# The last block's second product as seven half-size products, with the sums of its weights formed by accumulating DMAs in HBM

**Trace summary.** The page is one execution under the profiler, slowest core; times in us unless marked ns, Lnnn a source line. Parts: engine busy times, 40 slices in busy tenths (PEclk is TensorE's granted clock), DMA queues, the critical chain, the costliest instruction groups (busy, mean ns, idle before and its releaser), DMA issues.

```text
span 712.1 us, 11835 instructions
## 1 busy us (share of the span) xinstructions
PE 704.0 (99%) x4019; PEld 606.4 (85%) x4019; DVE 495.6 (70%) x754; ACT 391.9 (55%) x808; POOL 445.6 (63%) x455
## 2 busy tenths in 40 slices
PE   8999999999999999999999999999999999999998
PEld 6787667676777767999999999999988889998886
DVE  6238787887878786677986779888865548874221
ACT  6316565665656675454454445477754447775333
POOL 5954553453353474996969969788557768853221
PEclk9999999999999999999999999999999999999999
DMA  8647755665665503121002110012212233221202
GB/s 294 188 106 209 186 121 133 164 156 143 164 157 124 110 13 82 60 78 43 15 16 89 61 60 1 31 61 87 75 48 71 75 103 120 74 76 60 72 32 90
DMA packets 41772, 68.50 MB, mean 96 GB/s; under 512 B 10224, under 2 KB 17904, under 8 KB 41712
## 3 DMA queue, kind: packets, MB, share of 16 engines
q1 hardware_dynamic: 36048, 64.81, 31.9%
q10 hardware_dynamic: 5664, 2.93, 1.4%
HBM read 44.07 MB, written 3.19 MB: 66 GB/s over the span
## 4 chain that ended last, share of the span: by engine, by line
PE 95%; DVE 2%; DMA 1%; ACT 1%; issue 1%; SPq 0%
PE ps L1381 21%; PE ps L1383 21%; PE ps L1382 21%; PE ps L1507 9%; PE ps L1493 9%; PE ps L1481 5%; PE ps L1483 4%; PE ps L1450 1%; DMA wo_raw<-in_wo 1%; DVE neg_max L1163 1%; DVE g_lo L1299 1%; PE ps L1467 0%; PE ps L1415 0%; ACT probs L803 0%; PE ps L1421 0%
## 5 line engine op out<-in xcount | busy, mean ns | idle before, releaser
L638 POOL TENSOR_TENSOR b_lo<-stage,b_hi 128x512 fp32r<-128x512 f32 x94 | 111.3, 1185 | 101.9 <-ACT b_hi L886 101.7
L1299 DVE TENSOR_TENSOR g_lo<-gate,g_hi 128x384 fp32r<-128x384 f32 x96 | 83.7, 879 | 64.9 <-ACT g_hi L975 64.8
L1163 DVE TENSOR_REDUCE neg_max<-ps 128x1 f32<-128x768 f32 x96 | 91.2, 952 | 24.2 <-PE ps L1483 24.0
L803 ACT ACTIVATE probs<-ps,neg_max 128x768 f32<-128x768 f32 x96 | 86.7, 903 | 31.5 <-DVE neg_max L1163 30.8
L975 ACT CAST g_hi<-gate 128x384 fp32r<-128x384 f32 x96 | 49.2, 514 | 90.4 <-PE ps L1383 90.4
L1493 PEld LDWEIGHTS ps<-ident,probs 128*128 128x128 f32 x576 | 65.2, 140 | 17.7 <-issue 8.3
L1493 PE MATMUL ps<-ident,probs 128*128 128x128 f32 x576 | 78.1, 277 | 0.0
L1184 DVE TENSOR_TENSOR sum_lo<-sum_raw,sum_hi 128x768 fp32r<-128x768 f32 x64 | 65.5, 1026 | 14.4 <-ACT sum_hi L862 14.1
L595 POOL TENSOR_TENSOR x_lo<-x_raw,x_hi 128x384 fp32r<-128x384 f32 x15 | 15.3, 1018 | 95.8 <-PE ps L1493 70.0
L1224 DVE COPY probs_t<-ps 128x512 f32<-128x512 f32 x96 | 64.0, 682 | 16.1 <-PE ps L1493 15.7
L1383 PE MATMUL ps<-b_hi,g_lo 128*128 128x512 f32 x192 | 74.8, 390 | 0.0
(11 more groups left out here) (129 smaller groups left out, 1846.1 us busy)
## 6 DMA issues: line engine op xcount, KB each, us to landing
stage<-in_wio SPq DMA_DIRECT2D x64, 256.0 KB, 2.6
qk_ops<-qk_split SPq DMA_DIRECT2D x32, 384.0 KB, 5.6
stage<-in_w SPq DMA_DIRECT2D x46, 256.0 KB, 3.1
qk_raw<-in_qk SPq DMA_DIRECT2D x16, 384.0 KB, 4.9
qk_ops<-qk_split SPq DMA_DIRECT2D x32, 192.0 KB, 5.2
v_raw<-in_v SPq DMA_DIRECT2D x16, 192.0 KB, 2.6
recip_all<-recip_rows SPq DMA_DIRECT2D x32, 96.0 KB, 3.0
out<-out_sb ACTq DMA_DIRECT2D x11, 256.0 KB, 2.2
```

The source lines that it names most:

```text
L638: nc.gpsimd.tensor_tensor(b_lo[n % 2][:, cols], stage[n % 2][:, cols], b_hi[n % 2][:, cols].bitcast(F32), ALU.subtract).then_inc(s_lo[half ...
L803: nc.scalar.activation(probs[g % PROBS][:].rearrange("p (a b) -> p a b", a=2), scores[g % 2], ACT.Exp, bias=neg_max[:, g:g + 1], scale=1.0 ...
L1163: nc.vector.tensor_reduce(neg_max[:, g:g + 1], scores[g % 2], AX.XY, ALU.max, negate=True).then_inc(s_max, 1)
L1299: nc.vector.tensor_tensor(g_lo[i][:], hidden(q, c, f)[0][:], g_hi[i][:].bitcast(F32), ALU.subtract).then_inc(s_glo, 1)
```

**Old kernel.**

- Time, median of 3 runs: 714.46 us (713.01 to 716.13)
- Profiled execution, span: 712.1 us
- TensorE busy (matmul / weight load): 704.0 us (99%) / 606.4 us (85%)
- VectorE, ScalarE, GpSimd busy: 495.6, 391.9, 445.6 us
- Chain that ended last: PE 95%, DVE 2%, DMA 1%, ACT 1%
- Granted TensorE clock, mean: 1.000
- HBM read, written: 44.07 MB, 3.19 MB

**Task.**

```python
n_tokens, heads, seq, head_dim, d_model = 1536, 16, 768, 64, 512      # float32 throughout
# 1. clustered attention: a key is seen only by queries of the same cluster
attn = softmax(where(argmax(qn @ cn.T) == argmax(kn @ cn.T), scale * q @ k.T, -1e9)) @ v
x = attn.transpose(0, 2, 1, 3).reshape(1536, 512)
# 2. block 1: d_ff = 1024
h = ((x @ w1) * (x @ w2)) @ w3
x = h @ w_out                                  # w3 @ w_out is folded ahead (w_fold)
# 3. block 2: d_ff = 2048
h = x @ w_in                                   # "wide": 512 -> 2048
g = h * clip(h + 3.0, 0.0, 6.0) / 6.0
out = g @ w_out                                # "narrowing": 2048 -> 512
```

**Modification.**

- Order: both wide stages of block 2 now come one after the other, and one narrowing stage follows for all 1536 tokens.
- The narrowing is done by the seven-product scheme, with the token runs as the two row halves, the two halves of d_ff inside and the output's two column halves: 7 products of 8 steps, each step 6 output tiles by 3 passes of 256 columns. GpSimd forms the sums of the gated tiles (`gated_sum`), ScalarE and VectorE split tiles of 128x768, and combine the seven results (`take_product`, `take_sum`, `merge`).
- The weight sums for block 2 are no longer formed on chip. SyncE copies quarters of the two weight matrices from HBM to HBM (a `w_sum` slice, one quarter of each matrix, is 2.1 MB), GpSimd issues accumulating DMAs on top of them, and the loads of block 2 read the sums from there.
- VectorE, not GpSimd, makes the low parts of the narrowing's weights (`out_block_low`).

```diff
+        w_sum = nc.dram_tensor("w_sum", (5, 2, STEPS, P, QUAD), F32, kind="Internal").ap()
...
+            def copy_sums(into, source):
+                sp.dma_start(w_sum[into], source).then_inc(s_copied, 16)
...
                 spread_recips(u)
+            copy_sums(slice(0, 2), wq[1:3])
+            copy_sums(4, wq[0])
             for n in range(GATE0 + 2, BLOCKS):
+                if n == SECOND_COPY:
+                    sp.wait_ge(s_added, 16)
+                    copy_sums(2, w_sum[0])
+                if n == THIRD_COPY:
+                    sp.wait_ge(s_added, 32)
+                    copy_sums(3, w_sum[2])
+                if n == WIDE_FIRST[2]:
+                    sp.wait_ge(s_added, 48)
                 load_next(n)
...
+            def add_sums(k, into, source):
+                pool.wait_ge(s_copied, 16 * (k + 2))
+                if k:
+                    pool.wait_ge(s_added, 16 * k)
+                nc.gpsimd.dma_start(w_sum[into], source, accum_op=ALU.add, max_dma_last_dim=8192).then_inc(s_added, 16)
...
                     if f < STEPS - 1 or q >= 2:
                         prepare(n)
+                    if q == 0 and f == 1:
+                        add_sums(0, slice(0, 2), wq[0:2])
+                    if q == 1 and f == 4:
+                        add_sums(2, 3, wq[3])
...
+                    if q == 0 and i == 10:
+                        add_sums(1, 2, wq[2])
...
+            def gated_sum(k, f):
+                if k == 6:
+                    pool.wait_ge(s_prod, 4 * PRODUCTS)
+                    pool.wait_ge(s_gsum, f + 1)
+                    ins = nc.gpsimd.tensor_tensor(less_a11[f][:], pair[1][f][:], pair[0][f][:], ALU.subtract)
...
+            def gated_high(i):
...
+                nc.scalar.copy(o_hi[i % OUT_LEAD][:], factor_pair(i)[:]).then_inc(s_ghi, 1)
...
+            def gated_low(i):
+                dve.wait_ge(s_ghi, OUT_STEP0 + i + 1)
+                nc.vector.tensor_tensor(o_lo[i % OUT_LEAD][:], factor_pair(i)[:], o_hi[i % OUT_LEAD][:].bitcast(F32),
+                                        ALU.subtract).then_inc(s_glo, 1)
+
+            def out_block_low(n, half):
+                dve.wait_ge(s_hi[half], n + 1)
...
+                nc.vector.tensor_tensor(b_lo[n % 2][:, cols], stage[n % 2][:, cols], b_hi[n % 2][:, cols].bitcast(F32),
+                                        ALU.subtract).then_inc(s_lo[half], 1)
...
-            def out_tile(q, c, f, i):
-                d = hidden_set(q, c, f)
-                par = (OUT_FIRST[q] + f // 2) % 2
-                cols, half = slice(i * P, (i + 1) * P), halves[f % 2]
-                return three_passes(ps[:, DOWN_BANKS[q][c][i], :], g_hi[d][:, cols], g_lo[d][:, cols],
-                                    b_hi[par][:, half], b_lo[par][:, half], f == 0, f == F2T - 1)
...
+            def out_tile(i, t):
+                f, d, par = i % STEPS, i % OUT_LEAD, (OUT_FIRST + i // 4) % 2
+                bank = OUT_BANKS[i // STEPS % 2][t // 2]
+                rows, cols = slice(t * P, (t + 1) * P), slice(i % 4 * QUAD, (i % 4 + 1) * QUAD)
+                return three_passes(ps[:, bank, t % 2 * QUAD:(t % 2 + 1) * QUAD], o_hi[d][:, rows], o_lo[d][:, rows],
+                                    b_hi[par][:, cols], b_lo[par][:, cols], f == 0 and t % 2 == 0, f == STEPS - 1, True)
```

More of the change, by code:

```diff
@@ L125 @@
 MIXES = 16
+LATE = 2 * STEPS
+OUT_ORDER = (1, 2, 4, 5, 6, 7, 3)
+OUT_STEPS = 7 * STEPS
+OUT_LEAD = 5
+SECOND_COPY, THIRD_COPY = 14, 18
+OUT_BEGIN = {k: STEPS * i for i, k in enumerate(OUT_ORDER)}
+GATED_SUMS = {3 * i // 2 + 1: [(k, f)] for i, (k, f) in enumerate((k, f) for k in (6, 7, 3) for f in range(STEPS))}
 def block_of(n):
@@ L433, in load_next @@
                 for half in range(2):
-                    if kind == "out":
-                        source = wio[2 * of[1] + half][:, halves[1]]
-                    elif of < 2 * STEPS:
+                    sp.wait_ge(s_lo[half], n - 1)
+                    if before == "wide" and g < LATE:
+                        sp.wait_ge(s_sum, 4 * g + 4)
+                    into = stage[n % 2][:, halves[half]]
+                    if kind == "wide" and of < LATE:
                         source = w12[of % STEPS][:, halves[half]]
                     else:
[L439 to L443, removed]
+                        into = into.rearrange("p (k c) -> p k c", k=2)
+                        if kind == "wide":
+                            source = w_sum[3:5, 0, of % STEPS] if half else wq[2:4, 0, of % STEPS]
+                        else:
+                            k, f = OUT_ORDER[of // 2], of % 2 * 4 + 2 * half
+                            source = {1: wq[0], 2: wq[3], 4: w_sum[3], 5: w_sum[0], 6: w_sum[2], 7: w_sum[1], 3: wq[2]}[k][1, f:f + 2]
+                        source = source.rearrange("k p c -> p k c")
+                    sp.dma_start(into, source).then_inc(s_stage[half][n % 2], 16)
+                if kind == "wide" and of >= LATE:
+                    if of == LATE:
+                        sp.wait_ge(s_sum_lo, 2 * LATE)
+                    elif of >= LATE + 2:
+                        sp.wait_ge(s_sum_lo, sums_ready(of - 2))
+                    sp.dma_start(sum_in[of % 2][:].rearrange("p (k c) -> p k c", k=3),
+                                 w_sum[0:3, 0, of % STEPS].rearrange("k p c -> p k c")).then_inc(s_sum_in[of % 2], 16)
+            def copy_sums(into, source):
+                sp.dma_start(w_sum[into], source).then_inc(s_copied, 16)
             def load_wo(*tiles):
@@ L636, in block_low_next @@
                 pool.wait_ge(s_hi[half], n + 1)
-                cols = A22 if half and block_of(n)[0] == "wide" else halves[half]
+                cols = A22 if half and WIDE_FIRST[0] <= n < WIDE_FIRST[2] else halves[half]
                 nc.gpsimd.tensor_tensor(b_lo[n % 2][:, cols], stage[n % 2][:, cols], b_hi[n % 2][:, cols].bitcast(F32),
@@ L685, in whole, with less @@
                     return nc.gpsimd.tensor_tensor(tile[:], x_hi[:, cols].bitcast(F32), x_lo[:, cols].bitcast(F32), ALU.add)
-                def less(tile, other):
-                    return nc.gpsimd.tensor_tensor(tile[:], tile[:], other[:], ALU.subtract)
+                def less(into, tile, other):
+                    return nc.gpsimd.tensor_tensor(into[:], tile[:], other[:], ALU.subtract)
                 if part == 0:
@@ L704, in mix_part @@
                 else:
-                    ins = less(b21, b22)
+                    ins = less(b21, b21, b22) if q < 2 else less(b21, b22, b21)
                 ins.then_inc(s_mix, 1)
@@ L713, in fold_low @@
             def fold_low(q, c, f):
-                if c == 0 and q < 2:
+                if c == 0:
                     pool.wait_ge(s_fhi, F1T * q + f + 1)
@@ L756, in _ @@
                         mix_parts(q + 1, "wide", f)
+                    if q == 3 and f:
+                        first_gated_sum(f - 1)
+                if q >= 2:
+                    continue
                 order = down_order(q)
                 for i, (c, f) in enumerate(order):
[L759 to L779, removed]
@@ new lines, in _ @@
+                    if i + LEAD < len(order):
+                        fold_low(q, *order[i + LEAD])
+                    mix_parts(q + 1, "down", i)
+                    if q == 0 and i == 10:
+                        add_sums(1, 2, wq[2])
+                    n = WIDE_FIRST[q + 1]
+                    if i == 2 and q == 0:
+                        weight_sums(n)
+                        last_weight_sum(n)
+                    if i in (6, 8):
+                        block_low_next(n, i // 8)
@@ L781, in _ @@
+            first_gated_sum(STEPS - 1)
+            for i in range(OUT_STEPS):
+                for k, step in GATED_SUMS.get(i, ()):
+                    gated_sum(k, step)
         @block.scalar
@@ L876, in mix_high @@
                     act.wait_ge(s_mix, MIXES * q + k + 1)
-                    nc.scalar.copy(factor_of(q, part_k, r)[0], mix[{2: 1, 4: 0, 5: 2, 7: 3}[part_k]][:]).then_inc(s_mix_hi, 1)
+                    into, source = factor_of(q, part_k, r)[0], mix[{2: 1, 4: 0, 5: 2, 7: 3}[part_k]][:]
+                    if q >= 2 and part_k == 5:
+                        nc.scalar.mul(into, source, -1.0).then_inc(s_mix_hi, 1)
+                    else:
+                        nc.scalar.copy(into, source).then_inc(s_mix_hi, 1)
             def block_high_next(n, half):
@@ L960, in relu @@
                     source = parts[{11: 0, 12: 1, 22: 2}[which]][g % 2][:]
-                nc.scalar.activation(gate_tile(g, which)[:], source, ACT.Relu, bias=three[:]).then_inc(s_relu, 1)
+                nc.scalar.activation(gate_tile(g, which), source, ACT.Relu, bias=three[:],
+                                     scale=-1.0 if which > 20 else 1.0).then_inc(s_relu, 1)
             def hidden_high(q, c, f):
                 i = down_order(q).index((c, f))
-                if q < 2 and c == 0:
+                if c == 0:
```

(159 more changed lines are left out.)

337 lines of the change are left out of this document (151 added, 186 removed).

**Estimate beforehand.** TensorE, busy 99% at full clock, was taken as the bound: 714.5 - 10 + 17 + 8 + 4 = 733 us, put at 729 us as one or two waits may be partly hidden; range 703 to 756 us, slower 0.67.

**Outcome.** New time over old: 1.086, so slower.

The kernel after takes 776.92 us (773.20 to 778.04), the kernel before, run beside it, 715.17 us. The ratio is 1.086, with a 95% interval of 1.082 to 1.089: 62 us slower. The forecast was 729 us, and no more than 756.

The account below looks back on a forecast made before the run.

Parts of the forecast that it names:

- the gain that was counted: Narrowing: 576 matmuls of 512 columns (131 us) become 1008 of 256 columns, 121 us at 0.12 us each; 10 us gained.
- The splits of 128x768 by VectorE and ScalarE fit into a step of 2.1 us: Narrowing: VectorE's and ScalarE's splits of 128x768 were said to fit into each 2.1 us step.
- Copies ahead of block 10 stall TensorE 15 to 18 us: Block 1: 6.3 MB of copies hold the queue some 22 us, block 10 lands near 304 us; 17 us in the sum.
- Accumulating costs 8 us and the third copy 4: SyncE's accumulation wait and 2.1 MB copy ahead of block 14: about 8 us; third copy ahead of block 18: some 4.
- 256 columns start 0.12 us apart: Narrowing: 256-column matmuls keep the weight load's apparent pace, 0.12 us rather than 0.1135 us; the stage takes 121 us.
- The forecast's other side: HBM copies share engines with loads, 256 columns run at half the distance, nothing stalls: about 699 us; faster had chance 0.27.

**Why the forecast had the direction and missed the size.**

The forecast was slower by 14.5 us, with 756 us as its upper bound; the kernel was slower by 62 us. The cause of the outcome: with the copies and accumulating DMAs left out the kernel takes 733.7 us in place of 776.9, so these cost 43 us; with GpSimd's gated sums in the narrowing left out it takes 752.4 us, so these cost 24.5 us; with both left out it takes 710.1 us, 3.3 us less than the kernel before beside it. 43.2 + 24.5 - 3.3 is 64.4 us, against 61.8 measured. Of the rest, 1.8 us is that the kernel before took 715.2 us at the one time and 713.4 us at the other, and 0.9 us is overlap of the two losses or spread.

The direction was forecast for a sound reason in part: the DMA work alone outweighs the gain that was counted. But 29 us were summed for it (17 for the first copies, 8 and 4 for the rest) where it cost 43, and the narrowing, counted as a gain of 10 us, left the kernel 18.5 us above the one before (733.7 against 715.2). That second miss, of some 28 us, is the larger, and its step is the one on the splits.

- **"The splits of 128x768 by VectorE and ScalarE fit into a step of 2.1 us": this step failed, and it turned the one gain into a loss.** The narrowing was to take 121 us in place of 131; it took 149 us, from 622 to 771 us. A split of 128x768 takes VectorE 0.96 us by itself, but 2.56 to 2.59 us while GpSimd's sums run, and the weights' low part 2.33 us rather than 0.68; that is 3.6 us of VectorE's time for a step of 2.16 us. Without GpSimd's 24 sums, and with every VectorE instruction kept, the stage takes 124 us. The forecast put GpSimd's sums at nothing, though the trace of the kernel before shows what they do to VectorE. There the low part of 128x384 (count, busy, mean ns) took 1.27 us from 280 to 440 us, with GpSimd busy 138 of the 160 us, and 0.56 us from 660 to 700 us, with GpSimd busy a third of it, evidently at other moments:

```profile
L1299 DVE TENSOR_TENSOR g_lo<-gate,g_hi 128x384 fp32r<-128x384 f32 x24 | 30.1, 1273 | 3.8 <-ACT g_hi L975 3.7
...
L1299 DVE TENSOR_TENSOR g_lo<-gate,g_hi 128x384 fp32r<-128x384 f32 x20 | 11.2, 558 | 29.6 <-ACT g_hi L975 29.6
```

  The Trainium skill, page "SBUF — State Buffer", section "Who interferes with whom", says that a VectorE instruction with two SBUF inputs contends with a GpSimd instruction that reads SBUF, and calls the ports that they share an exclusive lock. The trace agrees: VectorE's instruction grows by about the same time at either size, 0.96 to 2.58 us and 0.68 to 2.33 us, as if it waited each time for one of GpSimd's.
- **"Copies ahead of block 10 stall TensorE 15 to 18 us": right in time, wrong in its reason.** The copies alone cost 19.3 us (753.0 against 733.7), and weight block 10, the first to be loaded behind them, landed at 301 us where 304 was said. The forecast put it on the order in SyncE's queue. With the same copies in ScalarE's queue the time was the same, 752.1 us, and the loads still took 21 us. With the copies cut into packets of 2 KB it was 742.3 us, and TensorE's wait behind late landings fell from 14.9 to 0.8 us; most of what was left, a wait of 5.7 us, came from ScalarE's 5.0 us to issue one of the copies. So it takes no shared queue: a few packets of 64 KB (some 3 us each) keep the loads from their turn. The Trainium skill, page "DMA: Bandwidth & Descriptors", section "Queues, rings and completion order", says that each DMA engine takes turns between the queues that have work, a packet at a time. The trace agrees in kind: beside 2 KB packets the loads landed after 7.6 us, beside 64 KB ones after 21.2 us, and there their queue moved only 0.10 MB in the 18 us from 279 us, though 1 MB was waiting in it.
- **The stall's place was off as well.** I had let it begin when TensorE needs block 10. It began at 286 us, half a step into the step before, since ScalarE's wait for that block's load stands ahead of its copy of the present product.
- **"Accumulating costs 8 us and the third copy 4": mis-sized.** All that follows the first copies cost 24 us, 15.3 of them in three waits. The accumulation took 27.3 us for 4.2 MB, close to the 30 assumed. Two things were left out. A load beside it landed after 10.7 us in the median rather than 2.9, so TensorE lost 4.9 us to waiting for a load already while it ran. And TensorE works at the lower of its two clock levels (1.2 GHz and not 2.4) for some time at or soon after the end of each gap: after the idle 16 us its matmuls of 384 columns start 0.32 us apart, in place of 0.17, and the granted clock is 0.81 in the 15 us from 300 us and 0.77 from 330 us. That the second and the third copy stand behind SyncE's waits, ahead of the loads of blocks 14 and 18, was in the forecast, and it cost more than was said: in the kernel that keeps the first copies alone, with neither waits nor accumulations, the two loads left 15 and 35 us earlier, the second in part because all before it was earlier too. How the 24 us divide between that order and the busy DMA engines is open.
- **"256 columns start 0.12 us apart": right.** They start 0.120 us apart where nothing waits, the distance read from transposes of 128 columns, and not the 0.1135 us that half of a 512-column matmul would be. So seven products in place of eight bring 7 us of the 131 (124 measured without GpSimd's sums), and 3.5 us of it go to short waits in the wide stages of block 2. The most that this form gave, with its sums left out, was 3.3 us. The forecast's other side, a gain of 17 us at half the distance, adds up to 697.5 us and not to its 699; nothing of it came.

Not tried: the same sums earlier in the attention stage, the whole kernel with copies in small packets, the second and third copy behind the loads in place of ahead of them, or the low parts put back on GpSimd; what any of these would bring is open.

**What to carry to other kernels.**

When TensorE is 99% busy, a scheme that trades products for sums has to hide every sum; cost each sum with its neighbours, by a row in which the other engine is busy too: here VectorE's two-input instructions went from 0.96 to 2.58 us. Bulk DMAs between HBM regions, in a stretch whose loads have only a block or two of lead, can stall the whole pipeline from another queue than that of the loads; look at how many packets they are, since the same bytes in 2 KB packets left 0.8 us of a wait of 14.9 us. Look too at what a queue has to wait for before its next load, and at how long the engine that issues a DMA is held by it (5.0 us here). And halving a matmul's columns can stop paying: 256 columns started 0.120 us apart, as 128 did, so read that distance from the shortest matmuls of the trace before counting the gain.

**What the runs showed of the hardware that I had not expected.**

- Copies of 6.3 MB in another queue delayed small DMAs as much as in the same queue (loads 21.2 us, a spread of 96 KB 20.0 us); in 2 KB packets it was 7.6 and 10.5 us, with the DMA engines at work for the copies as long (22 and 21 us).
- Issuing two copies in a row in 2 KB packets held ScalarE for 0.6 and 5.0 us; in 64 KB packets it was 0.6 us each.
- Two-input instructions of VectorE and GpSimd slow each other: VectorE's 128x768 took 2.56 to 2.59 us beside GpSimd's of the same size (2.44 to 2.48 us in the mean), and 0.96 us alone.
- An accumulating DMA between HBM regions moved 4.2 MB in 27.3 us, some 154 GB/s, and a copy 6.3 MB in about 20 us.
- In the narrowing, with TensorE idle 8.7 of the 30 us from 660 us in waits of up to 2.4 us, the granted clock was 0.91.
